# Layer 1's activation split anew: VectorE rectifies and squares, ScalarE scales by s, adds b and rounds

**Trace summary.** One profiled execution on the slowest core, in us unless ns is written; L12 is line 12 of the kernel. 1 busy time (PEld: TensorE's weight loads), 2 busy tenths in 40 slices (PEclk: granted clock), 3 DMA queues, 4 the chain that ended last, 5 costly groups with the idle time before them and its releaser, 6 DMA issues. The chain is left out here.

```text
span 1117.7 us, 23775 instructions
## 1 busy us (share of the span) xinstructions
PE 1093.1 (98%) x9504; PEld 970.7 (87%) x9504; DVE 767.8 (69%) x1440; ACT 501.0 (45%) x1225; POOL 113.1 (10%) x132
## 2 busy tenths in 40 slices
PE   6899999999999999999999999999999999999998
PEld 5678888888899999999898898999988889989987
DVE  5767676766678767667688766666677676666664
ACT  6655455555556434334345434334345434334331
POOL 2340000000024300000024300000013300000000
PEclk9999999999999999999999999999999999999999
DMA  7645344444123321221133221011022331231221
GB/s 277 207 154 189 110 157 129 145 138 144 65 95 114 132 114 39 76 114 38 76 133 113 95 76 39 38 76 39 38 95 91 118 114 38 76 114 38 77 76 38
DMA packets 28670, 112.74 MB, mean 101 GB/s; under 512 B 3088, under 2 KB 3216, under 8 KB 21648
## 3 DMA queue, kind: packets, MB, share of 16 engines
q1 hardware_dynamic: 28272, 111.16, 27.4%
q10 hardware_dynamic: 288, 0.07, 0.0%
HBM read 79.76 MB, written 31.46 MB: 100 GB/s over the span
## 5 line engine op out<-in xcount | busy, mean ns | idle before, releaser
L469 PE MATMUL h_ps<-x_hi,up_hi 128*128 128x256 f32 x1344 | 386.2, 287 | 6.8 <-DVE t_sb L777 1.7
L471 PE MATMUL h_ps<-x_hi,up_lo 128*128 128x256 f32 x1344 | 380.9, 283 | 0.0
L470 PE MATMUL h_ps<-x_lo,up_hi 128*128 128x256 f32 x1344 | 380.6, 283 | 0.0
L469 PEld LDWEIGHTS h_ps<-x_hi,up_hi 128*128 128x128 f32 x1344 | 256.0, 190 | 36.5 <-issue 6.0
L470 PEld LDWEIGHTS h_ps<-x_lo,up_hi 128*128 128x128 f32 x1344 | 256.5, 191 | 16.8
L471 PEld LDWEIGHTS h_ps<-x_hi,up_lo 128*128 128x128 f32 x1344 | 256.3, 191 | 0.0
L488 PE MATMUL acc_ps<-g_hi,down_hi 128*128 128x512 f32 x384 | 153.3, 399 | 0.5 <-DVE g_lo L822 0.5
L489 PE MATMUL acc_ps<-g_lo,down_hi 128*128 128x512 f32 x384 | 151.6, 395 | 0.0
L493 PE MATMUL acc_ps<-down_lo,g_hi 128*128 128x512 f32 x384 | 151.5, 395 | 0.0
L492 PE MATMUL acc_ps<-down_hi,g_hi 128*128 128x512 f32 x384 | 151.3, 394 | 0.0
L490 PE MATMUL acc_ps<-g_hi,down_lo 128*128 128x512 f32 x384 | 149.7, 390 | 0.0
(11 more groups left out here) (97 smaller groups left out, 1571.7 us busy)
## 6 DMA issues: line engine op xcount, KB each, us to landing
qkv_sb<-qkv_in SPq DMA_DIRECT2D x80, 320.0 KB, 4.2
x_raw<-x_scratch SPq DMA_DIRECT2D x18, 1024.0 KB, 4.8
part_scratch<-y SPq DMA_DIRECT2D x12, 1024.0 KB, 3.8
y<-part_scratch SPq DMA_DIRECT2D x12, 1024.0 KB, 4.7
in_raw<-w_up_in SPq DMA_DIRECT2D x16, 512.0 KB, 3.5
out_raw<-w_down_in SPq DMA_DIRECT2D x16, 512.0 KB, 4.4
x_scratch<-x_raw SPq DMA_DIRECT2D x6, 1024.0 KB, 8.4
x_scratch<-y SPq DMA_DIRECT2D x6, 1024.0 KB, 3.8
```

Of the source, the lines that this page charges most:

```text
L469: pe.matmul(h, wh, xh, start=(k == 0 and prod in OPENS), stop=False, skip_group_check=True)
L470: pe.matmul(h, wh, xl, start=False, stop=False, skip_group_check=True)
L471: mm = pe.matmul(h, wl, xh, start=False, stop=(k == 1), skip_group_check=True)
```

**Old kernel.**

| What | Value |
| --- | --- |
| time, median of 3 runs (lowest to highest) | 1117.84 us (1117.6 to 1119.15) |
| the profiled execution: its own time, its span | 1119.47 us, 1117.7 us |
| TensorE matmuls, busy | 1093.1 us, 98% |
| VectorE busy | 767.8 us, 69% |
| ScalarE busy | 501.0 us, 45% |
| granted TensorE clock | 1.0 in every stretch looked at |

**Task.**

```python
def _moe_ref(x, w_in, w_out, s, b):      # layer 1: x 3072x512, w_in 512x2048, w_out 2048x512
    h = x @ w_in
    r = np.maximum(h, 0.0)
    g = s * (r * r) + b                  # s > 0 and b are one number each
    return g @ w_out

def _moe2_ref(x, w_in, w_out):           # layer 2
    h = x @ w_in
    g = h - np.tanh(h)
    return g @ w_out
```

**Change tried.** For layer 1, `c11` is copied without the rectifier; both ScalarE rectifier operations on `t_sb` (`act_c2`, `act_c12`) go; VectorE's operation, s times t times t before, becomes max(t, 0) times t; ScalarE then scales by s and adds b in place into `t_sb`, waits for that result, and rounds it into `g_hi` with a copy; VectorE's `g_lo` is a plain subtraction. Layer 2 keeps its operations.

```diff
@@ ScalarE
             def act_c11(n):
...
-                    nc.scalar.activation(t_sb[:, n % 2, 0, 0:HALF], up_bank(n, 2), ACT.Relu).then_inc(c11_taken, 1)
+                    nc.scalar.activation(t_sb[:, n % 2, 0, 0:HALF], up_bank(n, 2), ACT.Copy).then_inc(c11_taken, 1)
 
             def act_c2(n):
...
-                if second(n):
-                    nc.scalar.activation(th[:, n % 2, 1], t, ACT.Tanh).then_inc(act_done[1], 1)
-                else:
-                    nc.scalar.activation(t, t, ACT.Relu).then_inc(act_done[1], 1)
+                nc.scalar.activation(th[:, n % 2, 1], t_sb[:, n % 2, 1], ACT.Tanh).then_inc(act_done[1], 1)
...
             def g_his(n, f):
                 act.wait_ge(value_ready[f], n + 1)
                 wait(act, down_done, n - 1)
-                if second(n):
-                    ins = nc.scalar.activation(g_hi[:, n % 2, f], t_sb[:, n % 2, f], ACT.Copy)
-                else:
-                    ins = nc.scalar.activation(g_hi[:, n % 2, f], t_sb[:, n % 2, f], ACT.Identity, bias=b_ap)
-                ins.then_inc(g_hi_ready[f], 1)
+                t = t_sb[:, n % 2, f]
+                if not second(n):
+                    nc.scalar.activation(t, t, ACT.Identity, scale=s_ap, bias=b_ap).then_inc(g_scaled[f], 1)
+                    act.wait_ge(g_scaled[f], n + 1)
+                nc.scalar.activation(g_hi[:, n % 2, f], t, ACT.Copy).then_inc(g_hi_ready[f], 1)
...
-                    if i == 10:
+                    if i == 10 and second(n):
                         act_c2(n)
                     if i == 12:
                         g_his(n, 1)
-                        act_c12(n)
+                        if second(n):
+                            act_c12(n)
@@ VectorE
             def value(n, f):
                 t = t_sb[:, n % 2, f]
-                dve.wait_ge(act_done[f], n + 1)
                 if second(n):
+                    dve.wait_ge(act_done[f], n - 2 * N_PASS + 1)
...
                 else:
-                    if f == 0:
-                        dve.wait_ge(c11_taken, n + 1)
-                    ins = nc.vector.scalar_tensor_tensor(out=t, in0=t, scalar=s_ap, in1=t, op0=ALU.mult, op1=ALU.mult)
+                    dve.wait_ge(c21_added if f else c11_taken, n + 1)
+                    dve.wait_ge(c22_added if f else c12_added, n + 1)
+                    ins = nc.vector.scalar_tensor_tensor(out=t, in0=t, scalar=0.0, in1=t, op0=ALU.max, op1=ALU.mult)
             def g_los(n, f):
...
-                else:
-                    dve.wait_ge(value_ready[f], n + 1)
-                    ins = nc.vector.scalar_tensor_tensor(out=lo, in0=t, scalar=b_ap, in1=hi,
-                                                         op0=ALU.add, op1=ALU.subtract)
-                ins.then_inc(g_ready[f], 1)
+                else:
+                    dve.wait_ge(g_scaled[f], n + 1)
+                nc.vector.tensor_tensor(lo, t, hi, ALU.subtract).then_inc(g_ready[f], 1)
```

More of the change, by code:

```diff
@@ L174, in build @@
         value_ready = [sem("value_ready0"), sem("value_ready1")]
+        g_scaled = [sem("g_scaled0"), sem("g_scaled1")]
         g_hi_ready = [sem("g_hi_ready0"), sem("g_hi_ready1")]
@@ L623, in act_c2 @@
                 act.wait_ge(c21_added, n + 1)
-                t = t_sb[:, n % 2, 1]
-                if second(n):
-                    nc.scalar.activation(th[:, n % 2, 1], t, ACT.Tanh).then_inc(act_done[1], 1)
-                else:
-                    nc.scalar.activation(t, t, ACT.Relu).then_inc(act_done[1], 1)
+                nc.scalar.activation(th[:, n % 2, 1], t_sb[:, n % 2, 1], ACT.Tanh).then_inc(act_done[1], 1)
             def act_c12(n):
                 act.wait_ge(c12_added, n + 1)
-                t = t_sb[:, n % 2, 0, HALF:TILE]
-                if second(n):
-                    nc.scalar.activation(th[:, n % 2, 0, HALF:TILE], t, ACT.Tanh).then_inc(act_done[0], 1)
-                else:
-                    nc.scalar.activation(t, t, ACT.Relu).then_inc(act_done[0], 1)
+                nc.scalar.activation(th[:, n % 2, 0, HALF:TILE], t_sb[:, n % 2, 0, HALF:TILE], ACT.Tanh)\
+                    .then_inc(act_done[0], 1)
             def g_his(n, f):
@@ L818, in g_los @@
                     dve.wait_ge(value_ready[f], n + 1)
-                    ins = nc.vector.tensor_tensor(lo, t, hi, ALU.subtract)
                 else:
-                    dve.wait_ge(value_ready[f], n + 1)
-                    ins = nc.vector.scalar_tensor_tensor(out=lo, in0=t, scalar=b_ap, in1=hi,
-                                                         op0=ALU.add, op1=ALU.subtract)
-                ins.then_inc(g_ready[f], 1)
+                    dve.wait_ge(g_scaled[f], n + 1)
+                nc.vector.tensor_tensor(lo, t, hi, ALU.subtract).then_inc(g_ready[f], 1)
             def drain(g, j):
@@ L860, in _ @@
             x_los(0, 7)
-            dve.wait_ge(s_b_loaded, 16)
             for n in range(N_ALL):
```

**Estimate beforehand.** TensorE, busy 98% of the span, was taken to bound the kernel; half f = 1 added nothing, half f = 0 added 4 x 0.65 = 2.6 us, giving 1120.5 us, 8 times in 10 between 1116.2 and 1123.5.

**After the run.** Run time stayed within half a per cent, up by 0.43%.

The changed kernel takes 1122.77 us (median of 6 runs, 1121.23 to 1123.7); the kernel before took 1118.19 us (6 runs, 1116.84 to 1119.15) beside it. The ratio is 1.0043, with a 95% interval of 1.0033 to 1.0054: 4.6 us slower, inside the forecast range and on the forecast side, and 1.7 times the forecast step (2.7 us).

What follows compares the result with a forecast made beforehand.

Steps and rivals of the forecast that it cites:

- forecast range: Whole kernel: 8 times in 10 the time lies between 1116.2 and 1123.5 us.
- forecast side: Whole kernel: slower by over 0.2%, chance 0.48; within 0.2% had 0.40, faster by over 0.2% had 0.12.
- forecast step (2.7 us): Whole kernel: the predicted slowdown, to 1120.5 us as the likeliest time.
- The chain of half f = 1: ScalarE, half f = 1: 632 and 724 ns operations become about 724 and 629 ns, so the chain hardly changes.
- The delay at each place, 0.65 us: ScalarE, half f = 0: the new copy waits for the scaled result and moves everything behind it by about 0.65 us.
- the four later tiles with attention: First pass, four of five attended tiles: exponentials stand before `c11`, so the delay reaches TensorE, 4 x 0.65 = 2.6 us.
- The first tile, left out of the sum: Only four of five attended tiles were charged; TensorE's short waits were claimed for layer 1 outside its first stretches.
- The way to the other side: VectorE no longer stands still for rectifiers, its work comes earlier, slack hides the later `c11`: 1116.3 us; no separate chance.
- The 0.9 us wait for `c12`: TensorE's wait for VectorE's `c12`, 0.9 us, would vanish if VectorE's work came earlier.

**Why the forecast had the right side and too small a size.**

**The main cause, shown.** Half f = 0 of a pair used to need one ScalarE operation at the start of the next pair; with the change it needs two, the second waiting for the first, and both stand in ScalarE's in-order queue ahead of `c11`, the copy that TensorE's next up product waits for. With the change made for that half alone the kernel took 1122.21 us, as with the whole change (1122.77 us, against 1118.19 us before); for the other half alone 1117.78 us; and with the whole change but `c11` taken first, 1116.99 us against 1117.66 us for the kernel before. TensorE waited 5.1 us for `c11` from 40 to 580 us, 0.8 us before. What is not told apart is ScalarE's order from VectorE's: with `c11` taken first, VectorE also made that half's remainder (`g_lo`) behind the sum `u3` and no longer ahead of it.

**What bounds the kernel.** The forecast said that TensorE does, so that lighter work elsewhere wins next to nothing and only a longer chain in front of it counts. Right: VectorE's busy time fell by 767.8 - 757.1 = 10.7 us and the kernel got slower.

**The chain of half f = 1.** The forecast held it for neutral, since ScalarE swaps a rectifier for a copy. Its two operations there got 0.09 us longer (632 + 724 ns before, 815 + 630 ns after), and with this half changed alone the time stayed: 1117.78 us, ratio 1.0002 (0.9992 to 1.0011).

**The delay at each place, 0.65 us.** The forecast let the new copy move everything behind it on ScalarE by 0.65 us, and charged that to TensorE in the four later tiles with attention, where exponentials fill ScalarE's queue ahead of `c11`: 4 x 0.65 = 2.6 us. The mechanism was right, the delay under-sized. The operation that scales and adds measured 815 ns where the forecast took the 724 ns of the one that only adds, and the dependent copy cannot overlap its predecessor: it started 0.04 us behind its end (217.23 + 0.84 = 218.07, start 218.11), and 0.02 to 0.04 us behind it in all 96 cases of the trace; before, the exponential at the same place started 0.14 us ahead of the end of its predecessor (214.81 + 0.75 = 215.56, start 215.42). The exponential behind them started 1.41 us after the first operation, 0.61 us before the change: 0.80 us more. TensorE's wait for `c11` at three of the four places rose from 0.25 or 0.26 us to 0.99 or 1.00 us, and at the fourth from none to 0.83 us: 0.83 + 3 x 0.74 = 3.05 us in all. Elsewhere the forecast let slack take the delay, and behind 280 us the trace after has no wait for `c11`: right.

**The first tile, left out of the sum.** This step failed. The forecast counted the four later attended tiles because their exponentials stand ahead of `c11`; the first tile has another placement and was given nothing. With the old operations kept in the first tile alone the kernel took 1120.32 us: beside 1117.66 us for the kernel before, the later tiles lose 2.7 us (1.6 to 3.8), close to the sum of the forecast, in part by luck, since their waits rose by 3.05 us and not by 2.6. The first tile has the remaining 2 us or so, a rough figure. A sign was there before: of TensorE's 6.8 us of waits from 40 to 580 us, 6.0 us lay before 75 us, in the first tile; the forecast set the first stretches apart and then gave them no term. The trace after the change shows one long wait for `c11` in this tile, 1.26 us at 67.44 us. There ScalarE had just stood idle for 1.24 us, up to 63.36 us, for GpSimd's work on freshly loaded weights, which ScalarE rounds ahead of `c11`; before the change it had no idle time at that rounding. With half f = 0 changed alone the loss was the same and that wait was missing. So which waits make up the 2 us stays open, and the loss of the single trace of the whole change from pair 0 to pair 3 (3.8 us) is larger than the runs give. That taking `c11` first gave back the whole loss says that the first tile's share goes with the order too.

**The way to the other side.** The forecast priced a relief: VectorE would no longer stand still for the rectifiers, which would bring other work forward. The 0.9 us wait for `c12`, which it named as one that would vanish, was 0.8 us after the change. The relief exists, but small: VectorE's idle time ahead of the squaring fell from 27.1 to 1.1 us, while its idle time ahead of the remainder `g_lo` rose from 33.2 to 71.4 us over all pairs; the wait moved rather than went. In the single trace with f = 1 changed alone, the pairs from 3 to 20 gain 1.1 us; with the whole change the same pairs lose 1.27 us, so the later `c11` costs more than that.

**The clock is not the cause.** The trace after shows a mean granted clock of 0.74 from 20 to 60 us, which the trace before does not. But the variant with `c11` taken first had 0.76 from 20 to 40 us and lost nothing, and of the six runs of the changed kernel the one at a mean clock of 1.000 took 1122.19 us, one at 0.994 took 1121.23 us. Nor is the fall peculiar to the change: of the 25 runs of the kernel before, 21 had a mean clock of 0.993 to 0.998, and they took 1116.07 to 1119.6 us (median 1117.26); the four at 1.000 took 1118.69 to 1119.59 us.

**What to carry to other kernels.**

Where one engine bounds the kernel, count a change by where its operations land in the in-order queues of the others, not by their number or busy time: find the operation in each queue that the bounding engine waits for, and keep everything that has slack behind it. Two dependent operations on one engine cost their full lengths, here 0.84 and 0.63 us with 0.04 us between, and lose the overlap that independent neighbours have, here 0.14 us. Look through the start of a kernel separately: here the first tile, which the sum gave nothing, took about 2 of the 4.6 us. When extra work has to go somewhere, turning the order round is the cheap test: here it took back the whole loss (1116.99 us, 1117.66 us before the change) without removing one operation.

**What was not expected of the hardware.**

TensorE's granted clock fell in the first tile in the changed kernel and in all four variants, and not in the one profile of the kernel before. That profile's mean clock was 1.000, as in only 4 of the 25 other runs of that kernel. Windows of 2 us of the trace after (matmul, weight load, VectorE, ScalarE and GpSimd busy us with counts, then granted clock, DMA share, GB/s):

```profile
20.00:22.00 2.00, 1.43 (x61) 1.26 (x64) 1.85 (x4) 1.33 (x2) 0.00 (x0) 1.00 0.82 237
22.00:24.00 2.00, 1.44 (x32) 1.15 (x26) 1.77 (x3) 1.61 (x3) 0.43 (x1) 1.00 0.95 369
24.00:26.00 2.00, 1.21 (x58) 1.19 (x57) 1.98 (x2) 0.41 (x2) 1.84 (x3) 0.85 0.68 204
26.00:28.00 2.00, 1.70 (x11) 1.35 (x6) 1.21 (x2) 0.86 (x2) 1.25 (x2) 0.50 0.40 67
...
36.00:38.00 2.00, 0.72 (x7) 0.54 (x6) 1.97 (x5) 1.59 (x11) 0.15 (x1) 1.00 0.05 20
```

The clock stands at 0.5, that is 1.2 GHz, from 26 us on and is back at 2.4 GHz by 36 us; it stands at 0.5 once more from 44 to 52 us. TensorE had been busy for 4.08 of the 6 us ahead of the fall; in the trace before it was busy for all 6 of them and the clock stayed up. The fall comes ahead of the first operation that the change touches (`c11` of pair 0, at 27.7 us), so the change did not set it off by its own work. With the old operations in the first tile the mean clock was 0.82 and 0.93 in the two stretches

```profile
20.00:40.00 20.00, 13.95 (x247) 12.12 (x248) 17.28 (x26) 13.03 (x35) 7.23 (x8) 0.82 0.77 256
40.00:60.00 20.00, 17.62 (x307) 14.74 (x305) 14.51 (x25) 10.37 (x30) 10.91 (x12) 0.93 0.45 146
```

and the pairs 0 to 3 took as long as before (step -0.01 us): there TensorE also waits for others, and a mean clock lower by that much cost nothing that shows.
